# Reordering the first block's extra work and the bank order of the down-projection in a fused convolution and two-layer MLP kernel

## The diff under test

In the first phase ScalarE's pieces 9, 10 and 11 and the two first taps move from before a chunk (4, 6, 8) to after an earlier or later one (1, 3, 5, 9), the rounding of the remainder moves from before chunk 10 to after chunk 9, and VectorE's low part of piece 10 moves from before chunk 8 to before chunk 10, behind the remainder's low part. In `down`, every chunk now takes the sides in the same bank order, all of `hi_ready` and `lo_ready` is waited for at its start, `main_step` counts both sides, and each step also waits for the previous step's last pass over the same accumulator (`main_step` 2S, `g_used` S).

```diff
--- before.py
+++ after.py
@@ -499,11 +499,12 @@
             act.wait_ge(half_set, 1)
 
             e = {n: [] for n in range(CH)}
-            e[1].append(lambda: weights_hi(0, 8))
-            w = lambda n: lambda: weights_hi(0, n)
-            phase(0, None, 0, 0, blk=0, extras=e,
-                  early={4: [w(9), lambda: tap0(0)], 6: [w(10), lambda: tap0(1)], 8: [w(11)],
-                         10: [lambda: round_mixed_rem(1, X1, None)], 14: [lambda: round_mixed(1, X1, None)]})
+            for j, n in ((1, 8), (3, 9), (5, 10), (9, 11)):
+                e[j].append(lambda n=n: weights_hi(0, n))
+            e[1].append(lambda: tap0(0))
+            e[5].append(lambda: tap0(1))
+            e[9].append(lambda: round_mixed_rem(1, X1, None))
+            phase(0, None, 0, 0, blk=0, early={14: [lambda: round_mixed(1, X1, None)]}, extras=e)
             e = {n + 2: [lambda n=n: weights_hi(1, n)] for n in range(8)}
             e[11] = [lambda: round_y(0, X2, None)]
             e[13] = [lambda: round_y_rem(0, X2, None)]
@@ -751,8 +752,8 @@
             e = {2: [w(5), w(6)],
                  4: [w(7), w(8), m(0, 1)],
                  6: [w(9), m(0, 2), m(0, 3), m(0, 4)],
-                 8: [w(10), m(0, 5), m(0, 6), m(1, 1)],
-                 10: [lambda: low_mixed_rem(1, X1), m(1, 2), m(1, 3)],
+                 8: [m(0, 5), m(0, 6), m(1, 1), m(1, 2)],
+                 10: [lambda: low_mixed_rem(1, X1), w(10), m(1, 3)],
                  12: [m(1, 4), m(1, 5), m(1, 6)],
                  14: [w(11), lambda: low_mixed(1, X1)]}
             phase(0, None, 0, 0, blk=0, early=e)
@@ -841,31 +842,33 @@
                 both = dn_rem[layer][:, j].rearrange("p a d -> p (a d)")
                 main = [(dn_hi[layer][:, j, :], g_hi[k]), (dn_lo[layer][:, j, :], g_hi[k]), (dn_hi[layer][:, j, :], g_lo[k])]
                 opens = j == 0 and not (isinstance(P0, int) and P0 == 0)
-                sides = ((0, 1), (1, 0)) if j % 2 == 0 else ((1, 0), (0, 1))
+                pe.wait_ge(hi_ready, S + 1)
+                pe.wait_ge(lo_ready, S + 1)
                 if opens:
                     pe.wait_ge(acc_drained, P0)
-                for side, halves in enumerate(sides):
-                    if side == 0:
-                        pe.wait_ge(hi_ready, S + 1)
-                    else:
-                        pe.wait_ge(main_step, S + 1)
+                first = isinstance(S, int) and S == 0
+                for side in range(2):
+                    if side == 1:
+                        pe.wait_ge(main_step, 2 * S + 1)
+                    elif not first:
+                        pe.wait_ge(main_step, 2 * S)
                     for n, (w, v) in enumerate(main):
-                        if side == 0 and n == 2:
-                            pe.wait_ge(lo_ready, S + 1)
-                        for t, rows in zip(halves, HALVES):
+                        for t, rows in zip((0, 1) if side == 0 else (1, 0), HALVES):
                             last = nc.tensor.matmul(acc[:, t, :], w[rows], v[rows, t, :],
                                                     start=(j == 0 and side == 0 and n == 0),
                                                     stop=(j == CH - 1 and side == 1 and n == 2))
-                    if side == 0:
+                    if final and side == 1:
+                        last.then_inc(main_summed, 1)
+                    else:
                         last.then_inc(main_step, 1)
-                    elif final:
-                        last.then_inc(main_summed, 1)
                     if side == 1:
                         pe.wait_ge(rem_own_done, S + 1)
-                    elif opens:
+                    elif not first:
+                        pe.wait_ge(g_used, S)
+                    if opens and side == 0:
                         pe.wait_ge(rem_drained, P0)
                     for n, v in enumerate((g_hi[k], g_lo[k])):
-                        for t, rows in zip(halves, HALVES):
+                        for t, rows in zip((0, 1) if side == 0 else (1, 0), HALVES):
                             last = nc.tensor.matmul(acc_rem[:, t, :], both[rows], v[rows, t, :],
                                                     start=(j == 0 and side == 0 and n == 0),
                                                     stop=(j == CH - 1 and side == 1 and n == 1))
```

## The program it belongs to

```python
# attention-like stage: 7-tap causal convolution, taps = softmax(weight) per head, 8 heads of 24 channels
out = np.einsum('hk,bskhg->bshg', w, x_unf)          # x: 2 x 4096 x 192
# layer 1: 192 -> 2048 -> 192
h = x @ w_in
g = np.where(h >= 1, h, np.where(h <= -1, 0.0, (h + 1) ** 2 / 4.0))
x = g @ w_out
# layer 2: 192 -> 2048 -> 192
r = np.maximum(x @ w_in2, 0.0)
out = (s * (r * r) + b) @ w_out2
```

## Baseline

| | |
|---|---|
| Median time of 3 | 1127.73 us (1127.68 to 1128.74) |
| Time of the profiled execution | 1127.73 us |
| Its span | 1125.6 us |
| TensorE busy | 1117.4 us (99%) |
| VectorE busy | 858.5 us (76%) |
| ScalarE busy | 691.8 us (61%) |
| Granted TensorE clock | 1.00 of full speed |

### One profiled run, no edit

One profiled execution on the slowest core, in us unless ns is written; L12 is line 12 of the kernel. 1 busy time (PEld: TensorE's weight loads), 2 busy tenths in 40 slices (PEclk: granted clock), 3 DMA queues, 4 the chain that ended last, 5 costly groups with the idle time before them and its releaser, 6 DMA issues.

```text
span 1125.6 us, 22944 instructions
## 1 busy us (share of the span) xinstructions
PE 1117.4 (99%) x9768; PEld 919.1 (82%) x9768; DVE 858.5 (76%) x776; ACT 691.8 (61%) x688; POOL 3.4 (0%) x16
## 2 busy tenths in 40 slices
PE   8999999999999999999999999999999999999998
PEld 6888888888888888888888888888888888888886
DVE  8998888687787767877788677787767877766665
ACT  6977765576555756566655666556655566664544
POOL 1000000000000000000000000000000000000000
PEclk9999999999999999999999999999999999999999
DMA  5121100000000000000000100001000000000000
GB/s 159 30 67 53 42 1 1 29 29 1 1 1 29 29 1 1 1 29 29 1 1 1 48 11 1 1 22 37 1 1 1 1 29 1 1 1 1 29 1 29
DMA packets 13044, 21.30 MB, mean 19 GB/s; under 512 B 1184, under 2 KB 5792, under 8 KB 12960
## 3 DMA queue, kind: packets, MB, share of 16 engines
q1 hardware_dynamic: 12880, 19.99, 6.1%
q0 software_dynamic: 64, 0.00, 0.0%
q10 hardware_dynamic: 16, 0.00, 0.0%
HBM read 13.70 MB, written 6.29 MB: 18 GB/s over the span
## 4 chain that ended last, share of the span: by engine, by line
PE 97%; DVE 2%; ACT 1%; issue 0%; ACTq 0%; DVEq 0%
PE acc L856 31%; PE h L809 30%; PE acc_rem L869 20%; PE h L822 15%; DVE mixed L631 0%; DVE mixed_rem L641 0%; DVE g L548 0%; ACT r L349 0%; PE h L953 0%; ACT g_hi L369 0%; ACT r L357 0%; DVE g L550 0%; DVE g L559 0%; PE h L961 0%; DVE x_rem L740 0%
## 5 line engine op out<-in xcount | busy, mean ns | idle before, releaser
L553 DVE SCALAR_TENSOR_TENSOR g<-r,scale,h 128x1024 f32<-128x1024 f32 x128 | 161.9, 1278 | 95.0 <-ACT r L352 94.9
L371 ACT ACTIVATE g_hi<-g,shift 128x1024 fp32r<-128x1024 f32 x128 | 147.8, 1155 | 116.2 <-PE acc_rem L869 107.0
L349 ACT ACTIVATE r<-h,half 128x1024 f32<-128x1024 f32 x128 | 138.2, 1113 | 115.4 <-PE h L822 114.9
L352 ACT ACTIVATE r<-h 128x1024 f32<-128x1024 f32 x128 | 127.5, 1025 | 127.1 <-PE h L822 123.6
L856 PE MATMUL acc<-g_lo,dn_hi 64*128 64x512 f32 x1024 | 199.5, 386 | 0.0
L856 PE MATMUL acc<-g_hi,dn_lo 64*128 64x512 f32 x1024 | 199.4, 386 | 0.0
L869 PE MATMUL acc_rem<-g_hi,dn_rem 64*128 64x512 f32 x1024 | 199.4, 386 | 0.0
L856 PE MATMUL acc<-g_hi,dn_hi 64*128 64x512 f32 x1024 | 199.4, 386 | 0.0
L869 PE MATMUL acc_rem<-g_lo,dn_rem 64*128 64x512 f32 x1024 | 199.4, 386 | 0.0
L809 PE MATMUL h<-x_rem,up_rem_hi 64*128 64x512 f32 x1016 | 197.9, 386 | 0.0
L572 DVE SCALAR_TENSOR_TENSOR g_lo<-g,shift,g_hi 128x1024 fp32r<-128x1024 f32 x128 | 164.1, 1282 | 36.6 <-ACT g_hi L371 36.6
(11 more groups left out here) (128 smaller groups left out, 1353.0 us busy)
## 6 DMA issues: line engine op xcount, KB each, us to landing
xraw<-in_x SPq DMA_DIRECT2D x7, 518.0 KB, 4.3
out<-res SPq DMA_DIRECT2D x7, 512.0 KB, 3.3
stage<-in_moe_w_out SPq DMA_DIRECT2D x6, 384.0 KB, 3.4
xraw_rem<-in_x SPq DMA_DIRECT2D x14, 129.5 KB, 3.9
out<-res_rem SPq DMA_DIRECT2D x7, 256.0 KB, 3.7
stage<-in_moe_w_in SPq DMA_DIRECT2D x6, 256.0 KB, 5.1
stage<-in_moe_w_in SPq DMA_DIRECT2D x2, 512.0 KB, 4.9
xraw<-in_x SPq DMA_DIRECT2D x2, 256.0 KB, 2.9
```

The costliest lines, as they stand in the source:

```text
L349: nc.scalar.activation(r[k][:], h[k][:], ACT.Relu, scale=0.5, bias=half[:, 0:1]).then_inc(r_ready if two else relu_done[k], 1)
L352: nc.scalar.activation(r[k][:], h[k][:], ACT.Relu).then_inc(r_ready, 1)
L371: nc.scalar.activation(g_hi[k][:], g[k][:], ACT.Identity, bias=shift[:, 0:1]).then_inc(hi_ready, 1)
L553: nc.vector.scalar_tensor_tensor(g[k][:], r[k][:], scale[:, 0:1], h[k][:], ALU.mult, ALU.mult).then_inc(h_used, 1)
```

## Forecast, written ahead of the run

The prediction took TensorE, 99% busy, to set the time, with ScalarE and VectorE nearly full in block 0. It added 0.6 + 0.3 + 1.9 = 2.8 us to 1127.7, about 1130.5, and predicted 1130.4 us, range 1128.1 to 1131.6.

## Timing with the edit

The edit cost 0.95% of the run time.

The changed kernel takes 1139.53 us (median of 4 runs, 1135.36 to 1140.02) against 1127.70 us before; the ratio is 1.0095, with a 95% interval of 1.007 to 1.0119. It is about 11.8 us slower. The granted clock is 1.00 of full speed all along, as before, and the engines have the same work.

A forecast was written before the change was run, and what follows sets the result against it.

The forecast's parts named there:

- The down steps should give or cost nothing: All 256 down steps on TensorE: the new bank order and waits were expected to change the time by nothing.
- a side change inside a down step costs nothing: Steady state on TensorE: a change of side (603.93 to 604.16) costs 0.23 us, the same as any pair of matmuls.
- the new waits are for work at least two pairs (0.45 us) old: Down step on TensorE: what the added waits wait for was taken as at least 0.45 us old.
- The bank order is free: Down step on TensorE: turning the bank order once more per odd chunk should cost nothing.
- The wait for `g_lo` at the start is free: Down step, read in steady stretches: `g_lo` is ready well before the step that now waits for it at its start.
- The opening costs 2.8 us: Block 0, ScalarE and VectorE nearly full: losses of 0.6, 0.3 and 1.9 us, which TensorE has no later slack to recover.
- The first tap before the relu of chunk 2: Block 0: the remainder's first tap (0.71 us) precedes a relu that already paces TensorE; about 0.6 us lost directly.
- The delay of VectorE behind the rounding of the odd chunk: Block 0: weight pieces and the second tap precede the rounding that VectorE's `g_lo` needs; 0.2 to 0.3 us net.
- The stall on weight piece 10: Block 0, down step of chunk 8: piece done near 63.1 against TensorE's arrival near 61.2, a stall of about 1.9 us.

## Afterwards

### Why the prediction was wrong, and where it was right

**The main cause.** The kernel became 11.8 us slower (1127.7 to 1139.5 us, ratio 1.0095), and 8.0 us of it come from which semaphore wait of the down step rides on its first weight load. Another 3.2 us come from the work moved in the first block, and 0.6 us from a wait for `g_lo` in the last phase. At the start of a down step the changed kernel waits for `hi_ready`, `lo_ready` and `main_step`, in this order. The load takes the first; the other two become an instruction of their own in TensorE's queue. In the odd chunk, which follows the even one with no `up_pair` between, `main_step` is updated only some 45 ns before the load is due (603.611 and 603.656 us). The wait instruction starts 28 ns after the update and lasts 51 ns, and the load behind it starts 60 ns late. The two halves of the array fall out of step there, and the passes of the odd chunk take 227 to 235 ns in place of 227 (those of the second side of the next even chunk 229 to 231). That is 0.067 us in each period of two chunks (8.680 against 8.613 us), or 8.4 us by 126 periods. With one line moved, so that `main_step` is waited for first, and nothing else changed, the kernel with the new down step alone went from a median of 1134.1 us (runs from 1130.9 to 1137.0) to 1128.3 us, and the whole changed kernel from 1139.5 to 1131.5 us. The late load by itself is not the whole of it: with the wait for `lo_ready` moved back before the third pass, the load is as late (60 ns), but the kernel took 1130.2 us, 2.5 more than before.

The Trainium skill, page Perfetto Trace Analysis, section Per-engine timelines, has the two cases: a sequencer-only instruction waits for its semaphores in the sequencer, which fetches the next only when it is done, while a TensorE instruction waits in a wait queue behind a sequencer that is already free. The trace agrees: the wait instruction is recorded at 603.639 for 51 ns and the load follows at 603.715, while the same `main_step` wait carried by a load, and updated as late (605.017), lets it start at 605.066 with the matmul before it. Where `lo_ready` comes late as well, in chunk 14 of the last phase, the wait instruction is recorded for 707 ns, until `lo_ready` has come.

**The down steps should give or cost nothing: wrong.** This is the step that failed. The prediction read from the rows of before that a side change inside a down step costs nothing (0.23 us, as any pair), which is true, and that the new waits are for work at least two pairs (0.45 us) old. The second holds only from start to start: the pair that `main_step` tells of starts 0.68 us before the step, but its update comes 0.27 us before the step's first matmul and some 45 ns before its load is due. And the side change of before had one wait, which rode on the load; the new start of a step has three. A wait's age was taken as the only thing that counts, and how it is carried was not asked. The term was set to 0 and measured 8.6 us: 8.0 for the order of the waits and 0.6 at the end of the kernel.

**The bank order is free: right.** With the new waits and the old bank order the kernel still took 1136.9 us, with the same 8.680 us for a period. With the new bank order and `main_step` first the period was that of before.

**The wait for `g_lo` at the start is free: right in the steady stretch, wrong at the end.** The last two chunks of the kernel have no `up_pair` ahead of them. TensorE stood 0.46 us before the first of them, which started 0.6 us later. The prediction looked at the steady stretch alone.

**The opening costs 2.8 us: right, and a little short.** With the old down step and the new opening the kernel took 1130.9 us, 3.2 more. Its timeline against that of before gives the three terms. The first tap before the relu of chunk 2 cost 0.55 us (0.6 predicted; TensorE at 30.42 in place of 29.87). The delay of VectorE behind the rounding of the odd chunk cost 0.6 us (0.3 predicted; VectorE waited 1.5 us for `g_hi`, up to 42.78). The stall on weight piece 10 made 1.9 us (1.9 predicted): its low part began at 62.27 us behind the `g_lo` that waited 1.07 us for ScalarE, and the down step of chunk 8 started at 63.35 us in place of 60.32. The direction was right because of these terms, which make the kernel slower by themselves (ratio 1.0027, 1.0013 to 1.0042). But they are 3.2 of the 11.8 us, and the other 8.6 came from where nothing was expected. The range of 1128.1 to 1131.6 us would have just held if the down step had cost only the 0.6 us at the end (1131.5 us with the order of the waits changed).

**What stays open.** Why the late load costs 20 ns a period when two waits stand there and 67 when three do is not settled. The drift of the halves goes with it, but nothing was run that sets the drift alone, and that run changed both the number of waits and the place of the one for `lo_ready`. The new down step alone gave two runs near 1131 and two near 1137 us, and with the old bank order one and three. The lower ones are what the halves in step would give (1130.2 us with two waits, and 0.6 of the tail), but no trace of such a run was taken, so this was only argued. The split of the 11.8 us is that of the more frequent runs of the changed kernel (1139.5 and 1140.0); its fastest took 1135.4, and what differs there was not traced either.

### What to carry to other kernels

Where a TensorE instruction needs several semaphores, write the wait that is met last first: here the first in program order was the one that the weight load carried in each of the kernels. The ones met long ago may go into an instruction of their own, which then costs nothing (some 250 of them cost 0.0 us here up to the last two chunks). Before calling an added wait free, count the waits that the instruction already has, and look for rows of the queue (EVENT_SEMAPHORE) in the trace, which no busy share shows. And when filler work moves between slots of two engines that run in order, follow the queue up to the slot that TensorE waits for: the stall on weight piece 10 could be worked out from the timelines to 0.1 us.

### What the runs showed of the hardware

A wait instruction in TensorE's queue started 28 to 29 ns after the late semaphore's update and was recorded for 51 ns, and the weight load behind it came 60 ns later than one that carries the wait itself. Two 64-row matmuls that run at the same time start 3 to 4 ns apart. With the late load behind three waits they were up to 25 ns apart, and the down passes slowed from 227 to as much as 235 ns a pair on average, while after their first two the `up_pair` passes kept 227 ns and kept the distance. With the same late load behind two waits they stayed 2 to 5 ns apart. TensorE's busy share was 99% in every one of these kernels, and the 8 us lost to the order of the waits show only in its busy time in us, in the mean length of a matmul (386 to as much as 391 ns) and in the load queue.
